# Token product of a fused attention and MLP kernel taken in a cosine pass and a sine pass

**Trace summary.** One profiled execution on the slowest core, in us unless ns is written; L12 is line 12 of the kernel. 1 busy time (PEld: TensorE's weight loads), 2 busy tenths in 40 slices (PEclk: granted clock), 3 DMA queues, 4 the chain that ended last, 5 costly groups with the idle time before them and its releaser, 6 DMA issues.

```text
span 482.7 us, 7495 instructions
## 1 busy us (share of the span) xinstructions
PE 442.0 (92%) x2752; PEld 379.5 (79%) x2752; DVE 230.9 (48%) x421; ACT 163.4 (34%) x400; POOL 212.7 (44%) x154
## 2 busy tenths in 40 slices
PE   0798999999979496999999999699999999999997
PEld 0576777777758375999999997488788779999885
DVE  2688777767648999200000038852524212222322
ACT  2355656556525554411111124332422231111221
POOL 2399999860001859534444316900000045444352
PEclk9999999999989978999999999799999999999999
DMA  5453664311000000070000003310000200000122
GB/s 195 175 160 96 186 187 147 114 63 40 1 3 1 0 1 1 0 262 0 1 0 0 0 0 98 98 34 0 1 0 0 87 1 1 0 0 0 65 103 93
DMA packets 10736, 26.75 MB, mean 55 GB/s; under 512 B 1361, under 2 KB 2385, under 8 KB 10705
## 3 DMA queue, kind: packets, MB, share of 16 engines
q1 hardware_dynamic: 9360, 21.11, 13.7%
q0 software_dynamic: 1344, 5.24, 2.9%
HBM read 23.20 MB, written 3.15 MB: 55 GB/s over the span
## 4 chain that ended last, share of the span: by engine, by line
PE 73%; DVE 13%; POOL 6%; DMA 2%; ACT 2%; issue 2%; SPq 0%; DVEq 0%; ACTq 0%; POOLq 0%
PE ps L1060 18%; PE ps L1062 18%; PE ps L1061 18%; PE ps L1109 6%; PE ps L1081 4%; PE ps L1091 4%; DVE red L946 2%; PE ps L1075 2%; DMA lims_i<-in_window 2%; DVE xtl L802 2%; DVE ps L949 1%; DVE red L942 1%; DVE red L952 1%; PE ps L1122 1%; PE ps L1116 1%
## 5 line engine op out<-in xcount | busy, mean ns | idle before, releaser
L1060 PE MATMUL ps<-tok_hi,zl 128*128 128x384 f32 x192 | 65.1, 339 | 4.9 <-POOL zl L484 4.9
L1061 PE MATMUL ps<-tok_lo,zh 128*128 128x384 f32 x192 | 64.9, 338 | 0.0
L1062 PE MATMUL ps<-tok_hi,zh 128*128 128x384 f32 x192 | 64.8, 337 | 0.0
L559 ACT ACTIVATE probs<-ps,neg_max 128x288 f32<-128x288 f32 (+2 forms) x96 | 46.0, 494 | 53.3 <-DVE neg_max L796 53.3
L976 DVE TENSOR_TENSOR x_t<-ps,x_t 128x768 f32 (+1 forms) x8 | 7.7, 959 | 79.6 <-PE ps L1062 79.6
L796 DVE TENSOR_REDUCE neg_max<-ps 128x1 f32<-128x288 f32 (+2 forms) x96 | 36.3, 419 | 13.7 <-PE ps L1081 13.5
L474 POOL TENSOR_TENSOR zi_sb<-x_sb,sin_x 128x512 f32 (+1 forms) x12 | 16.7, 1392 | 58.6 <-ACT cos_x L644 58.6
L1060 PEld LDWEIGHTS ps<-tok_hi,zl 128*128 128x128 f32 x192 | 36.5, 190 | 5.6 <-issue 4.9
L1061 PEld LDWEIGHTS ps<-tok_lo,zh 128*128 128x128 f32 x192 | 36.6, 191 | 0.0
L1062 PEld LDWEIGHTS ps<-tok_hi,zh 128*128 128x128 f32 x192 | 36.6, 191 | 0.0
L529 POOL TENSOR_TENSOR vl<-vn_sb,vh 128x768 fp32r<-128x768 f32 x8 | 19.6, 2446 | 37.2 <-ACT vh L693 37.2
(11 more groups left out here) (143 smaller groups left out, 1119.2 us busy)
## 6 DMA issues: line engine op xcount, KB each, us to landing
stage<-in_w_tok SPq DMA_DIRECT2D x12, 384.0 KB, 3.3
k_raw<-in_k_t SPq DMA_DIRECT2D x8, 448.0 KB, 4.0
q_raw<-in_q_t SPq DMA_DIRECT2D x8, 384.0 KB, 3.2
v_raw<-in_v_p SPq DMA_DIRECT2D x8, 384.0 KB, 3.1
out<-o_sb SPq DMA_DIRECT2D x12, 256.0 KB, 2.0
stage<-in_w_sp SPq DMA_DIRECT2D x6, 384.0 KB, 3.2
in_raw<-in_moe_w_in POOLq DMA_DIRECT2D x1, 2048.0 KB, 8.3
th_raw<-in_moe_w_theta POOLq DMA_DIRECT2D x1, 1024.0 KB, 10.9
```

What stands on the lines that cost most here:

```text
L559: act.activation(probs[i % 2][:, 0:ncols(i), h], s_ps[i % 2][:, h, 0:ncols(i)], ACT.Exp, bias=neg_max[:, i % 2, h:h + 1], accum_out=sums[: ...
L1060: pe.matmul(dst, w_lo, m_hi, start=first, stop=False)
L1061: pe.matmul(dst, w_hi, m_lo, start=False, stop=False)
L1062: return pe.matmul(dst, w_hi, m_hi, start=False, stop=last)
```

**Old kernel.**

| | us |
|---|---|
| median of 3 runs | 483.01 (481.7 to 486.74) |
| the profiled execution, its own time | 484.55 |
| its span, from the first to the last instruction | 482.7 |
| PE busy | 442.0 |
| DVE / POOL / ACT busy | 230.9 / 212.7 / 163.4 |

**Task.**

```python
# x: [2, 768, 512] out of the attention (8 heads of 64), window 128, 4 sink tokens
theta = x @ w_theta                                  # [2, 768, 512]
zr, zi = x * cos(theta), x * sin(theta)
y = einsum('ts,bsd->btd', w_tok_r, zr) + einsum('ts,bsd->btd', w_tok_i, zi)
u = x + y
x2 = u + maximum(u @ w_ch, 0)
h = maximum(x2 @ w_in, 0); u2, v = h[..., :512], h[..., 512:]
v_n = (v - mean(v)) / sqrt(var(v) + 1e-6)
v_s = einsum('ts,bsd->btd', w_spatial, v_n) + b_spatial[None, :, None]
out = (u2 * v_s) @ w_out
```

**Patch.**

1. **Two passes.** The 16 token blocks are put in another order: c = 0 (cosines) for all batches and channels, then c = 1 (sines). Each block has its own 36 matmuls, its own start in PSUM and its own `add_y` (16 in place of 8). Sines are taken between the `z_high` of blocks 3 to 8. The products x*cos and x*sin move from POOL to DVE, one channel tile of one batch at a time.
2. **Rounding.** ACT does the first step of `reduce` as a copy with scale and bias; DVE keeps four.
3. **Begun in the last pair.** `x_high` and `x_low` of tiles 0 and 1 run in the last pair, and PE does theta(0) ahead of the last `times_v` and theta(1) behind it. Angles have four PSUM banks in place of two.
4. **Weights in place.** Token weights are loaded into the place of their low half; POOL splits six tiles in the attention, one per pair, and six in the cosine pass. w_in is loaded late in the cosine pass and split by ACT and DVE in the sine pass. ACT and DVE split the spatial weights in the chunks, two tiles in each.

```diff
+        def z_of(turn):
+            return turn // (BATCH * KC), turn // KC % BATCH, turn % KC
+        def theta_ps(t):
+            return banks[(0, 2, 3, 1, 2, 3)[t // 2]][:, t % 2, :]
@@ SyncE
+                sp.dma_start(tok_raw[:, 2 * no:2 * no + 2, :], w_tok[:, 2 * no:2 * no + 2, :]).then_inc(s_wtok[no], 16)
+            sp.wait_ge(s_zused, TURNS)
+            for t in range(TILES // 2):
+                sp.dma_start(sp_raw[:, 2 * t:2 * t + 2, :], w_sp[:, 2 * t:2 * t + 2, :]).then_inc(s_spl[t], 16)
@@ GpSimd (split_tok now does one tile; rotate and the spatial split are gone)
+            for no in range(2, 2 * PAIRS - 1):
+                split_pair(no, no % 2)
+                split_tok(no - 1)
+            z_low(0)
             for b in range(2):
+                pool.wait_ge(s_theta[b], GT // 2)
+            pool.dma_start(ch_raw[:, :, :], ...)
+            for turn in range(1, TILES + 1):
+                z_low(turn)
+                split_tok(TILES + turn - 1)
+            z_low(TILES + 1)
+            pool.wait_ge(s_zl, TILES + 2)
+            pool.dma_start(in_raw[:, :, :], ...)
+            for turn in range(TURNS // 2, TURNS):
+                z_low(turn)
+                if turn < TURNS // 2 + KC:
+                    split_ch(turn - TURNS // 2)
@@ ScalarE
+                    if i >= TILES - 2 and last:
+                        act.wait_ge(s_split, 5 * (2 * PAIRS - 1))
+                        act.wait_ge(s_xt, 2 * (2 * PAIRS - 1))
+                        x_high(i - TILES + 2)
...
+            def rounded(t):
+                act.wait_ge(s_theta[t % 2], t // 2 + 1)
+                act.activation(cos_sb[:, t, :], theta_ps(t), ACT.Copy, scale=1.0 / (2 * math.pi), bias=ROUND)
+            for k in range(HALVES + 1):
+                for b in range(2):
+                    act.wait_ge(s_theta[b], k + 1)
+                    x_high(2 * k + 4 + b)
+                    rounded(2 * k + b)
+                if k >= 1:
+                    cosines(k - 1)
             for b in range(2):
+                rounded(2 * (HALVES + 1) + b)
+            cosines(HALVES)
+            act.wait_ge(s_g_iota, 1)
+            z_high(0)
             for b in range(2):
+                act.wait_ge(s_theta[b], HALVES + 2)
+            z_high(1)
+            for b in range(2):
+                rounded(2 * (HALVES + 2) + b)
+            cosines(HALVES + 1)
+            z_high(2)
+            cosines(HALVES + 2)
+            for turn in range(3, 3 + TILES):
+                z_high(turn)
+                for j in range(2):
+                    sines(2 * (turn - 3) + j)
+            act.wait_ge(s_in_raw, 16)
+            for turn in range(3 + TILES, 3 + TILES + KC):
+                z_high(turn)
+                act.activation(in_hi[:, turn - 3 - TILES, :], in_raw[:, turn - 3 - TILES, :], ACT.Copy)
+            z_high(TURNS - 3)
+            act.wait_ge(s_u, TURNS - KC)
             u_high(0)
+            for turn in range(TURNS - 2, TURNS):
+                z_high(turn)
@@ VectorE
+            for k in range(TILES):
+                if k < TILES - 2:
+                    for b in range(2):
+                        x_low(2 * k + 4 + b)
+                reduce(k)
+                if k >= HALVES:
+                    z_product(k - HALVES if k == HALVES else k - HALVES + 1)
+                if k == HALVES:
+                    z_product(1)
+            for turn in range(TURNS):
+                add_y(turn)
+                if turn + KC < TURNS:
+                    z_product(turn + KC)
+                if turn >= TURNS - KC:
+                    input_low(turn - TURNS + KC)
+                if turn == TURNS - 3:
+                    u_low(0)
@@ TensorE
+            theta(0)
             times_v(2 * PAIRS * TILES - 1, TILES - 1, 2 * PAIRS - 1, PAIRS - 1, 1)
+            theta(1)
             turn_o(2 * PAIRS - 1, 1)
             turn_x(2 * PAIRS - 1, PAIRS - 1, 1, 1)
+            for t in range(2, GT):
+                if t >= 4 * 2:
+                    pe.wait_ge(s_theta_used[t % 2], t // 2 - 2)
+                theta(t)
```

More of the change, by code:

```diff
@@ L178, in attn_moe_gmlp @@
-        stage = [at(f"stage{b}", stage_at + SEQ * 4 * b, [P, SEQ], F32) for b in range(2)]
+        o_sb = [at(f"o_sb{b}", e2_at + 6144 + 2048 * b, [P, DM], F32) for b in range(2)]
         b_row = at("b_row", stage_at, [P, SEQ], F32)
@@ L274, in attn_moe_gmlp @@
         s_ch_w = sem("w_ch_split")
[L275 removed]
+        s_spl = [sem(f"sp_loaded{j}") for j in range(NCHUNK)]
         s_sphi = sem("sp_hi_made")
@@ L492, in _, with z_low @@
-            for j in range(4):
-                rotate(GT // 4 - 1, j, both=False)
-            for c in range(2):
-                z_low(0, 1, c)
-            for b in range(2):
-                pool.wait_ge(s_theta[b], GT // 2)
-            pool.dma_start(in_raw[:, :, :], w_in.rearrange("(c p) n -> p c n", p=P)).then_inc(s_in_raw, 16)
-            pool.dma_start(ch_raw[:, :, :], w_ch.rearrange("(c p) n -> p c n", p=P)).then_inc(s_ch_raw, 16)
+            def z_low(turn):
+                c, b, n = z_of(turn)
+                pool.wait_ge(s_zh, turn + 1)
+                pool.tensor_tensor(zl[turn % 2][:, :, :], trig[c][:, b * TILES:(b + 1) * TILES, n * P:(n + 1) * P],
+                                   zh[turn % 2][:, :, :].bitcast(F32), ALU.subtract).then_inc(s_zl, 1)
@@ L604, in _ @@
             act.wait_ge(s_xt, 2 * 2 * PAIRS)
-            for j in range(4):
-                x_high(0, j)
+            for t in range(2, 4):
+                x_high(t)
             act.wait_ge(s_general, 3)
@@ new lines, in _ @@
+            cosines(HALVES + 1)
[8 more added lines that the diff above has]
+                z_high(turn)
+                act.activation(in_hi[:, turn - 3 - TILES, :], in_raw[:, turn - 3 - TILES, :], ACT.Copy).then_inc(s_in_hi, 1)
@@ L852, in pair @@
                         copy_x(no, n, b, 0)
+                    if i >= TILES - 2 and last:
+                        x_low(i - TILES + 2)
             dve.wait_ge(s_qk, 32)
@@ L958, in _ @@
-            for n in range(GT // 4):
-                for half in range(2):
-                    if n < GT // 4 - 1:
-                        for b in range(2):
-                            x_low(n + 1, 2 * half + b)
-                    reduce(n, half)
-            for j in range(4):
-                b, turn = j % 2, GT // 2 - 2 + j // 2
-                dve.wait_ge(s_z[b], 2 * turn + 1)
-                tile = slice(GT - 4 + j, GT - 4 + j + 1)
-                dve.tensor_tensor(x_sb[:, tile, :], x_sb[:, tile, :],
-                                  cos_x[b][:, :].rearrange("p (o n) -> p o n", o=1), ALU.mult).then_inc(s_z[b], 1)
@@ L1246, in _ @@
+            for turn in range(TURNS):
+                token_block(turn)
             pe.wait_ge(s_ch_w, 2 * KC)
             def chunk(n):
+                high, low = (uh_0, ul_0) if isinstance(n, int) and n == 0 else (uh, ul)
                 wait_later(pe, s_hv_sb, VT * n)
```

354 lines of the change are left out of this document (140 added, 214 removed).

**After the run.** Faster: a run takes 5.2% less time than it did.

The kernel after takes 459.4 us (458.11 to 462.87, 5 runs) where the kernel before took 483.01 in the same session: a ratio of 0.9483, interval 0.944 to 0.9525. The forecast was 459.2. The total is right. Its term for the last pair and the angles is 2.1 us too large, the others are off by up to 1.1 us, and the medians lie 2.0 us further apart than the two profiled runs, which hides it.

A forecast was written before the change was run, and what follows sets the result against it. PE was taken as the bound, busy 442 of 482.7 us, with only idle and low clock to win. 2.0 + 13.9 + 1.7 - 0.5 + 6.7 = 23.8 us off 483.0 gave 459.2 us; range 455 to 467.5.

The forecast's parts named there:

- term for the last pair and the angles: Last pair through angle stage: first token block starts at 173.5 and not 187.4, 13.9 us won.
- Start: Attention start: one token tile less ahead of the w_theta split shortens DVE's wait; 2.0 us won, bounds 0 and 2.7.
- the 2.73 us of POOL time: Attention start: POOL time of the one token tile no longer ahead of the w_theta split, 2.73 us.
- Last pair: End of attention: two angle tiles done early, the other ten start five us later at 143.7; 0.6 us net gain.
- Clock: Around the angles: short idle pieces of PE again bring low clock; 1.7 us lost once, bounds 0 and 3.4.
- Angle stage: Angles: DVE's turn falls from 6.14 to 4.94 us, so PE with 5.52 a turn becomes the bound.
- the 0.5 counted: Start of token block 0: PE idle 0.5 us ahead of it, no fall of the clock counted.
- Rival B: Angle stage: ACT sets the pace, a turn taking 6.5 us; 466 us in all, chance 0.15.
- Token product: Two passes: same 576 matmuls without the slow stretch, 100.5 us; 1.7 us won, less 0.5 at block 2.
- the 0.5 at block 2: Token product: add_y(0), late on DVE beside POOL, may delay block 2; 0.5 us lost, bounds 0 and 2.
- Rivals C and D: Token product: C, cosine pass fed late, 468 us, chance 0.12; D, every block waits and clock falls, 499 us, 0.03.
- Chunk 0: Chunk 0: with POOL idle it takes a quiet chunk's 33.07 us in place of 39.8; 6.7 us won.

The follow-up runs named there:

- no_branch: Kernel after without the general path, its flag read and the jump on all engines; 456.7 us, ratio 0.9388 to the kernel before.
- before_no_branch: Kernel before without its general path, nothing else changed; 484.76 us, ratio 0.9981 to the kernel before.
- turns_first: Kernel after with theta(0) and theta(1) both moved behind the last turn_o and turn_x; 454.03 us, ratio 0.9355 to the kernel before.
- turns_no_branch: Kernel after with theta(0) and theta(1) behind the last turns and the general path left out; 455.85 us, ratio 0.9385 to the kernel before.
- theta_between: Kernel after with theta(0) between the last times_v and turn_o, theta(1) behind turn_x; 454.81 us, ratio 0.9359 to the kernel before.
- sines_first: Kernel after with the six sines of batch 0 ahead of z_high(0) on ACT; 464.55 us, ratio 0.9602 to the kernel before.
- round_on_dve: Kernel after with the rounding back on DVE, four banks kept; 465.77 us, ratio 0.9597 to the kernel before.
- both_late: Kernel after with w_in split behind the last token block and the spatial split on POOL beside chunk 0; 466.52 us, ratio 0.9609 to the kernel before.
- w_in_late: Kernel after with w_in split only behind the last token block; 461.01 us, ratio 0.9506 to the kernel before.
- sp_on_pool: Kernel after with the spatial split back on POOL beside chunk 0; 461.54 us, ratio 0.9505 to the kernel before.

**Why the prediction was right, and where it was not.**

**Start: right in kind, 1.35 us where I said 2.0 (1.6 on the mean of all traces).** `den` takes 0.65 us and PE's 1.68 us of idle is gone. The bound was that idle; the 0.3 above it, taken from the 2.73 us of POOL time, had no row behind it.

**Last pair: the step that failed.** "That is all this edit gives PE ... 0.6 us net" rests on theta(2) starting 1.53 us after the copy of x. From M to theta(2) I had 10.8 us (143.7 - 132.92); it took 12.94. The missing 2.1 us is the jump, shown by no_branch, which takes 10.82. It was in the kernel before, under two queued tiles (before_no_branch), and the edit took that cover away. I had asked of each engine what was queued behind a moved instruction, but not what control flow stood between. And that x comes 4.9 us later is itself a cost which two tiles done early only just repay: with the jump uncovered and the slow clock behind the gap, the same two tiles behind the turns are 5.7 us better.

**Clock: mechanism right, size off.** "I keep 1.7 once": it fell once, at the place named, for 4.6 us at 0.50, which is 2.3. Ahead of it PE had stood still for 4.25 us. The jump is not needed for the fall: it comes behind the 2.13 us of no_branch too. Where no wait of PE there is above 1.31 us (turns_first, turns_no_branch, theta_between) the clock does not fall at all, so my lower bound of 0 was the case to be had.

**Angle stage: right.** From theta(2) to the first token matmul I forecast 173.5 - 143.7 = 29.8 us, and it took 29.78, with 0.6 us more of slow clock, 0.3 less at the end, and matmuls at 0.227 us in place of 0.230, another 0.3: the feed of block 0 left PE idle for 0.19 us and not for the 0.5 counted. PE sets the pace of the stage, and the chain over ACT and POOL to the first z is through just in time (sines_first shows that it has no slack). Rival B is out: PE did not wait for ACT.

**Token product: 2.3 won, 1.2 forecast.** No block waits: the 0.5 at block 2 was not needed, and all 576 matmuls run at full clock, 99.95 us where 100.5 was worked out from a mean with the ends of the slow stretch, and 0.38 us of idle at one block of the kernel before, in it. Rivals C and D are out. The Trainium skill's rule that VectorE and GpSimd hold each other up (SBUF — State Buffer, "Who interferes with whom") names tensor_scalar among the operations that can be hit, beside those with two SBUF inputs, and the trace agrees: the tensor_scalar L927 takes 3.04 for 0.75 us, `z_low` 2.5 for 1.86, and both lie inside a block of 6.25 us. round_on_dve shows how near the edge it is: 1.2 us more of DVE per turn brings the wait at block 2.

**Chunk 0: right, 6.5 for 6.7, but my reason was half of it.** I gave POOL's absence as what makes the chunk quiet. both_late, w_in_late and sp_on_pool show that either of two edits, POOL's absence or the early w_in, wins nearly all of it.

**The total was right by luck in part.** The traces give 21.6, 2.2 under the forecast sum of 23.8, and 2.1 of that is the jump. The medians give 23.6. Before's profiled run stood 1.5 above its median and after's 3.5, and 2.0 is what that adds. The other runs of the kernel after have no trace, but beside the other kernels' traces this one has the latest first score of all (15.64 us) and the longest wait ahead of theta(2) (4.25 where six others have 3.71 to 3.83), so part of the 2.1 us is this run's and not the kernel's. The rest of the agreement is 1.1 us more in the token product against 0.65 less at the start.

**What to carry to other kernels.**

Before moving work of an engine ahead of a late input, look for a branch behind it. Here a jump over a large block that is not executed showed as 1.6 to 2.1 us on PE and 2.7 to 2.9 us on DVE, as 1.31 us on PE with one tile of 2.76 us queued ahead of it, and as nothing with two; the clock can come on top. Starting a later stage early pays only if it does not stand ahead of what completes that stage's input. And undo edits in pairs before pricing them: two causes that each hide in the same slack look nearly worthless one at a time.

**What the runs showed of the hardware that I had not expected.**

- A jump over an unexecuted path, with the read of its flag: 1.6 to 2.1 us seen on PE, 2.69 to 2.92 us on DVE, no gap on ACT. In the kernel after five packets of instructions are loaded between 141 and 147 us, and none between 138 and 144 us without the jump.
- The length of a wait does not settle what the granted clock does. 2.21 us of idle in round_on_dve was followed by 3.68 us at 0.57 and 2.13 us in no_branch by 3.02 us at 0.51, but 3.26 us in sines_first by 1.00; and the four runs of the latter kernel split evenly between mean clocks of 0.995 and 0.985, 5.2 to 6.4 us apart.
- A DVE tensor_scalar with one SBUF input is held by POOL as well: the pair L927 took 3.04 us beside POOL's `z_low` and 0.75 to 0.76 alone. Not so where the other operand is in PSUM: the pair L930, beside POOL's L446, took 1.28 us, where it takes 1.29 us alone.

```profile
179.06 1.28 DVE L930 TENSOR_TENSOR ps<-ps,cos_sb 128x512 f32<-128x512 f32 x2
```

```profile
178.94 1.91 POOL L446 TENSOR_TENSOR tok_lo<-tok_raw,tok_hi 128x768 fp32r<-128x768 f32 x1
```
